# Storing a two-layer MLP's results from feature-major buffers, element by element

**Profile.** One profiled execution on the slowest core, in us unless ns is written; L12 is line 12 of the kernel. 1 busy time (PEld: TensorE's weight loads), 2 busy tenths in 40 slices (PEclk: granted clock), 3 DMA queues, 4 the chain that ended last, 5 costly groups with the idle time before them and its releaser, 6 DMA issues.

```text
span 1212.9 us, 27594 instructions
## 1 busy us (share of the span) xinstructions
PE 1164.7 (96%) x10080; PEld 1090.0 (90%) x10080; DVE 880.5 (73%) x1208; ACT 750.7 (62%) x1296; POOL 737.2 (61%) x546
## 2 busy tenths in 40 slices
PE   0888999999999999999999999999999999999998
PEld 0676789999999999989999998998889988899997
DVE  7769768587795868779586886858778685876442
ACT  1676565665656566566665657666665656656564
POOL 7695656556565655656565565655656565565554
PEclk9999999999999999999999999999999999999999
DMA  5221000000010000001000000000000000000000
GB/s 148 80 95 35 34 2 18 32 17 32 3 46 0 17 32 17 32 0 49 0 17 32 17 32 0 26 23 17 32 17 32 0 17 32 13 0 3 11 1 27
DMA packets 13879, 31.50 MB, mean 26 GB/s; under 512 B 1316, under 2 KB 7586, under 8 KB 13856
## 3 DMA queue, kind: packets, MB, share of 16 engines
q1 hardware_dynamic: 13856, 31.19, 8.1%
HBM read 24.89 MB, written 6.29 MB: 26 GB/s over the span
## 4 chain that ended last, share of the span: by engine, by line
PE 92%; DVE 6%; DMA 1%; issue 1%; ACT 1%; SPq 0%; DVEq 0%
PE h L334 24%; PE h L318 19%; PE acc L376 16%; PE acc L366 13%; PE acc L356 11%; PE acc L347 8%; DVE tap L820 1%; DVE conv L800 1%; DVE g_full L836 1%; DMA x_tile<-in_x 1%; PE acc L414 1%; PE acc L418 0%; DVE pre L827 0%; DVE conv L820 0%; DVE conv_tail L810 0%
## 5 line engine op out<-in xcount | busy, mean ns | idle before, releaser
L1002 POOL TENSOR_TENSOR g_lo<-g_full,g_hi 128x512 fp32r<-128x512 f32 x511 | 691.6, 1354 | 460.3 <-ACT g_hi L601 459.3
L601 ACT ACTIVATE g_hi<-g_full 128x512 fp32r<-128x512 f32 x512 | 322.6, 630 | 113.8 <-PE acc L376 100.9
L840 DVE SCALAR_TENSOR_TENSOR g_full<-pre,h 128x512 f32<-128x512 f32 x256 | 174.1, 680 | 139.0 <-ACT pre L588 138.9
L827 DVE TENSOR_SCALAR pre<-h 128x512 f32<-128x512 f32 x240 | 165.6, 690 | 140.5 <-PE h L334 139.6
L585 ACT ACTIVATE pre<-pre 128x512 f32<-128x512 f32 x240 | 151.8, 633 | 173.5 <-DVE pre L827 171.6
L588 ACT ACTIVATE pre<-h 128x512 f32<-128x512 f32 x256 | 153.4, 599 | 129.8 <-PE h L334 126.6
L318 PE MATMUL h<-feed_hi,in_lo 64*128 64x512 f32 x512 | 205.5, 401 | 5.8 <-DVE g_full L836 2.9
L347 PE MATMUL acc<-g_lo,out_tail 64*128 64x512 f32 x508 | 200.2, 394 | 5.9 <-POOL g_lo L1002 5.9
L334 PE MATMUL h<-feed_hi,in_lo 64*128 64x512 f32 x512 | 204.7, 400 | 0.0
L356 PE MATMUL acc<-g_lo,out_tail 64*128 64x512 f32 x508 | 202.2, 398 | 0.0
L347 PE MATMUL acc<-g_hi,out_tail 64*128 64x512 f32 x508 | 202.1, 398 | 0.0
(11 more groups left out here) (117 smaller groups left out, 3312.6 us busy)
## 6 DMA issues: line engine op xcount, KB each, us to landing
x_tile<-in_x SPq DMA_DIRECT2D x14, 960.0 KB
result<-o_tile SPq DMA_DIRECT2D x16, 384.0 KB, 2.3
stage_out<-in_moe_w_out SPq DMA_DIRECT2D x8, 384.0 KB, 4.7
stage_in<-in_moe_w_in SPq DMA_DIRECT2D x8, 256.0 KB, 3.2
stage_tail<-in_moe_w_in SPq DMA_DIRECT2D x16, 128.0 KB, 3.5
gen<-in_weight_gen SPq DMA_DIRECT2D x16, 112.0 KB, 2.2
x_tile<-in_x SPq DMA_DIRECT2D x1, 768.0 KB
x_tile<-in_x SPq DMA_DIRECT2D x2, 283.5 KB
```

Of the source, the lines that this page charges most:

```text
L601: nc.scalar.activation(g_hi[:, f % RING, :], g_full[:, f % RING, :], ACT.Copy).then_inc(hi_ready, 1)
L827: nc.vector.tensor_scalar(pre[:, f % RING, :], h_bank[f % RING][:, :], 0.0, None, ALU.min).then_inc(min_ready, 1)
L840: nc.vector.scalar_tensor_tensor(out=g_full[:, slot, :], in0=pre[:, slot, :], scalar=1.0, in1=h_bank[slot][:, :], op0=ALU.min, op1=ALU.mul ...
L1002: nc.gpsimd.tensor_tensor(g_lo[:, slot, :], g_full[:, slot, :], g_hi[:, slot, :].bitcast(F32), ALU.subtract).then_inc(lo_ready, 1)
```

**Starting point.**

| | before |
|---|---|
| time, median of 3 runs | 1214.85 us (1214.27 to 1217.87) |
| profiled execution: time / span | 1214.74 / 1212.9 us |
| PE busy | 1164.7 us (96%) |
| DVE / ACT / POOL busy | 880.5 (73%) / 750.7 (62%) / 737.2 us (61%) |
| granted TensorE clock, mean | 0.994 |
| chain that ended last | PE 92%, DVE 6%, DMA 1% |
| DMA packets, bytes | 13,879, 31.50 MB |
| store of a tile (`result<-o_tile`, 384 KB) | 16 times, 2.3 us from issue to landing |

**Reference program.**

```python
w = softmax(weight_gen, axis=-1)                                # [2, 4096, 8 heads, 7 taps]
out = np.einsum('bshk,bskhg->bshg', w, x_windows)               # 7 earlier rows of x, 24 features a head
x = out.reshape(8192, 192)
h = x @ moe_w_in;  g = np.where(h > 0, h, np.exp(np.minimum(h, 0)) - 1);  x = g @ moe_w_out   # 192->2048->192
h = x @ moe2_w_in; g = h * np.clip(h + 3, 0, 6) / 6;            return g @ moe2_w_out         # 192->2048->192
```

**Change tried.** For tiles 0 to 14 the transposes, `copy_o` and SyncE's store are gone. ScalarE issues eight DMAs a tile in `store_z`: four from `z_main` (128 x 128 elements each) and four from `z_tail` (64 x 128). They write to `out_features`, a view of the output in which neighbouring elements of a source row lie 64 x 192 floats apart. `copy_z` (for `z_main`) and `sum_z` (for `z_tail`) wait until all eight stores of the tile before have landed; a memset of `z_tail` raises that semaphore once at the start. The last tile is turned and stored as before.

```diff
+    out_features = out.rearrange("(p r) d -> d r p", r=rows)
...
-                sp.wait_ge(o_ready, 2 * (t + 1))
-                sp.dma_start(out_rows[:, bass.ds(t * tile_rows, tile_rows), :], o_tile[:, :, :]).then_inc(o_stored, 16)
...
+            sp.wait_ge(o_ready, 3)
+            sp.dma_start(out_rows[:, (tiles - 1) * tile_rows:, :], o_tile[:, :, :]).then_inc(o_stored, 16)
+            sp.wait_ge(z_stored, stores * (tiles - 1) + 1)
...
-                phase(c0 + steps // 2, 0, t + 2, 0, 0, (1, 1, t, 1), z_turns(t, 2 * t + 2))
+                phase(c0 + steps // 2, 0, t + 2, 0, 0, (1, 1, t, 1), z_read(t))
...
-            def copy_z(phase_no, acc, part):
+            def copy_z(phase_no, tile, acc, part):
...
+                else:
+                    act.wait_ge(z_stored, stores * tile + 1)
...
+            def store_z(t, part):
                 if part == 0:
+                    act.wait_ge(z_copied, 2 * (t + 1))
+                    for j in range(tile_rows):
+                        act.dma_start(out_features[0:P, t * tile_rows + j, :], z_main[:, j * P:(j + 1) * P],
+                                      allow_slow_non_contiguous=True).then_inc(z_stored, 16)
                 else:
+                    act.wait_ge(z_summed, 2 * (t + 1))
+                    for j in range(tile_rows):
+                        u, c = j // 2, j % 2
+                        act.dma_start(out_features[P:d_model, t * tile_rows + j, :],
+                                      z_tail[u * tail:(u + 1) * tail, c * P:(c + 1) * P],
+                                      allow_slow_non_contiguous=True).then_inc(z_stored, 16)
...
                     if 9 <= f < 11:
-                        copy_o(t, 1, f - 9)
+                        store_z(t, f - 9)
...
             def sum_z(t, acc):
                 dve.wait_ge(z_copied, 2 * t + 1)
+                dve.wait_ge(z_stored, stores * t + 1)
...
+            nc.gpsimd.memset(z_tail[:, :], 0.0).then_inc(z_stored, 1)
```

More of the change, by code:

```diff
@@ L183, in build_program @@
         z_turned = sem("z_turned")
+        z_stored = sem("z_stored")
         o_ready = sem("o_ready")
         o_stored = sem("o_stored")
+        stores = 16 * 2 * tile_rows
         first_late = 4 * (2 * chunks - 2)
@@ L288, in _ @@
                              x_rows[:, bass.ds((t + 3) * tile_rows - halo, halo + tile_rows), :]).then_inc(x_loaded, 16)
-                sp.wait_ge(o_ready, 2 * (t + 1))
-                sp.dma_start(out_rows[:, bass.ds(t * tile_rows, tile_rows), :], o_tile[:, :, :]).then_inc(o_stored, 16)
[L291 to L294, removed]
+            sp.wait_ge(o_ready, 3)
+            sp.dma_start(out_rows[:, (tiles - 1) * tile_rows:, :], o_tile[:, :, :]).then_inc(o_stored, 16)
+            sp.wait_ge(z_stored, stores * (tiles - 1) + 1)
+            sp.wait_ge(o_stored, 16)
         @block.tensor
@@ L535, in x_turns, with z_read @@
                         12: (lambda: turn_half_done(n), lambda: turn_end(x_block, 0, x_turned), None, None)}.get
-            def z_turns(t, n):
-                return {8: (lambda: z_ready_to_turn(t), lambda: turn_begin(z_block, 1),
-                            lambda: turn_half_done(n), lambda: turn_end(z_block, 1, z_turned))}.get
+            def z_read(t):
+                return {8: (lambda: z_ready_to_turn(t), None, None, None)}.get
             pe.wait_ge(id_ready, 1)
@@ L550, in _ @@
                 c0 = steps + t * steps
-                phase(c0, 1, t, 1, 1, (0, 0, t + 1, 0), x_turns(t + 2, 2 * t + 1))
-                phase(c0 + steps // 2, 0, t + 2, 0, 0, (1, 1, t, 1), z_turns(t, 2 * t + 2))
+                phase(c0, 1, t, 1, 1, (0, 0, t + 1, 0), x_turns(t + 2, t + 1))
+                phase(c0 + steps // 2, 0, t + 2, 0, 0, (1, 1, t, 1), z_read(t))
             last_c = steps * (tiles - 1)
@@ L557, in _ @@
             phase(last_c + steps // 2, 1, tiles - 1, 0, 0, (1, 1, tiles - 2, 1),
-                  z_turns(tiles - 2, 2 * (tiles - 2) + 1))
+                  z_read(tiles - 2))
             end_c = last_c + steps
@@ L641, in copy_z, with copy_last @@
                     act.wait_ge(up_main, steps // 2 * phase_no)
+                else:
+                    act.wait_ge(z_stored, stores * tile + 1)
                 src, dst = [(acc_tail[acc][tail:P, :], z_low), (acc_main[acc][:, :], z_main[:, :])][part]
                 nc.scalar.activation(dst, src, ACT.Copy).then_inc(z_copied, 1)
-            def copy_o(t, side, part):
+            def store_z(t, part):
                 if part == 0:
[L648 to L654, removed]
-                else:
-                    dst, src = tail_out(side)
-                nc.scalar.activation(dst, src, ACT.Copy).then_inc(o_ready, 1)
+                    act.wait_ge(z_copied, 2 * (t + 1))
+                    for j in range(tile_rows):
+                        act.dma_start(out_features[0:P, t * tile_rows + j, :], z_main[:, j * P:(j + 1) * P],
+                                      allow_slow_non_contiguous=True).then_inc(z_stored, 16)
+                else:
+                    act.wait_ge(z_summed, 2 * (t + 1))
[4 more added lines that the diff above has]
+                                      allow_slow_non_contiguous=True).then_inc(z_stored, 16)
+            def copy_last():
+                act.wait_ge(z_turned, 2)
+                nc.scalar.activation(o_tile[:, 0:3, 0:P], turned[0][:, 0:3 * P].rearrange("p (j d) -> p j d", d=P),
+                                     ACT.Copy).then_inc(o_ready, 1)
             def phase(q0, c0, tile1, side=None):
@@ L723, in during_l1 @@
                     if 5 <= f < 7:
-                        copy_z(2 * t + 3, 1, f - 5)
+                        copy_z(2 * t + 3, t, 1, f - 5)
                     if 9 <= f < 11:
-                        copy_o(t, 1, f - 9)
+                        store_z(t, f - 9)
                 phase(q0, q0c, None, during_l2)
@@ L745, in during_last @@
                 if 5 <= f < 7:
-                    copy_z(phases - 1, 1, f - 5)
+                    copy_z(phases - 1, tiles - 2, 1, f - 5)
                 if 9 <= f < 11:
-                    copy_o(tiles - 2, 1, f - 9)
+                    store_z(tiles - 2, f - 9)
             phase(last_q, last_q // 2, None, during_last_but_one)
@@ L752, in _ @@
             round_g(last_q + pair - 1, steps - 1, last_q // 2 + steps - 1)
-            copy_z(phases, 0, 0)
-            copy_z(phases, 0, 1)
-            copy_o(tiles - 1, 0, 0)
+            copy_z(phases, tiles - 1, 0, 0)
+            copy_z(phases, tiles - 1, 0, 1)
+            copy_last()
         @block.vector
@@ L982, in _ @@
             sum_z(tiles - 1, 0)
-            dve.wait_ge(z_turned, 2 * tiles)
-            dve.wait_ge(o_stored, 16 * (tiles - 1))
+            dve.wait_ge(z_turned, 2)
             nc.vector.tensor_copy(o_tile[:, 3, 0:P], turned[0][:, 3 * P:4 * P]).then_inc(o_ready, 1)
@@ L1013, in _ @@
                                     base=0, pattern=[[-1, P]], channel_multiplier=1).then_inc(id_ready, 1)
+            pool.wait_ge(id_ready, 1)
+            nc.gpsimd.memset(z_tail[:, :], 0.0).then_inc(z_stored, 1)
             pool.wait_ge(att, 6)
```

**Outcome.** Run time went up by 272.5%.

| | before | after |
|---|---|---|
| time, median of 4 runs | 1214.64 us (1214.27 to 1217.87) | 4525.42 us (4496.63 to 4560.18) |
| ratio of times, 95% interval | | 3.725 (3.695 to 3.755) |
| profiled execution: time / span | 1214.74 / 1212.9 us | 4496.63 / 4494.8 us |
| PE busy | 1164.7 us (96%) | 1232.8 us (27%) |
| granted TensorE clock, mean | 0.994 | 0.635 |

A forecast was written before the change was run, and what follows sets the result against it. TensorE bounds the kernel (96% busy). Adding 15 tiles' longer periods to about 1215 us gave 3,030 us for the drain alone, 3,830 us with ScalarE held; it predicted 3,700 us, 8 times in 10 between 2,300 and 6,200.

The forecast's parts named there:

- One packet a float: Stores of a tile: pieces of four bytes, 98,304 elements a tile, 6,144 for each of 16 DMA engines.
- The DMA engines' price of it as the limit: Draining a tile's stores: each of 16 DMA engines handles 6,144 pieces at 30 ns, 184 us a tile.
- The price of a piece: Tiny store packets: a line through 120 ns (3,072 B) and 56 ns (896 B) leaves about 30 ns at no bytes.
- ScalarE held at the issue: ScalarE might stand still while its queue takes the pieces, stopping round_g and TensorE: period near 246 us, time 3,830 us.
- the case where only the drain counts: Next tile's z_main and z_tail wait for all stores: period at least 184 + 9 = 193 us, time about 3,030 us.
- the case where ScalarE is held as well: ScalarE's hold at the issues adds 62 us to 184 us: period near 246 us, time 3,830 us.
- The period: Loop time per tile: from 71.7 us to at least 193 us, or near 184 + 62 = 246 us with ScalarE held.
- The saving of the transposes: TensorE loses twelve half transposes a tile, about 0.22 us each, priced with overlap at 0.5 us a tile, 7 us in all.
- The way to the other side: DMA engines overlap tiny packets, each under 10 ns; stores fit 62 us, TensorE keeps its saving: 1,208 us; faster by over 0.3%: 0.04.

**Why the prediction was right in direction and short in size.**

The main cause of the outcome: each tile is stored as 98,304 packets of four bytes, and these take 240 to 260 us to drain, against 72 us for all the work of a tile. ScalarE, which issues the stores, stands still meanwhile, 3,297 us in all over 15 tiles, against a loss of 3,282 us between the profiled executions. With SyncE issuing the stores ScalarE was not held, and 2,821 of the 3,311 us of loss stayed: the drain alone costs those, and the hold adds 490. With the same eight DMAs a tile and the same waits, but runs of 512 B in place of single floats, the kernel took 1217.5 us.

- **One packet a float: right. The DMA engines' price of it as the limit: open in part.** The trace counts 1,476,480 packets in the store's queue, which is the number of floats and 16 more for each DMA. With the stores issued from two queues at once a tile still took 237 us, so the limit is shared and lies behind the queues. That it is the engines is not shown; with the same number of packets the price changed from 28 to 79 ns with where they landed, so the landing place has a part in it.
- **The price of a piece: the step that failed.** The prediction drew a line through packets of 3,072 and 896 B and read 30 ns at no bytes, 184 us a tile. The pieces took 36 ns from `z_main` and 45 ns from `z_tail`, some 240 us a tile. Two large sizes could not show this: the price differed with where the pieces land, 28 ns with neighbours 768 B apart, 36 at 49,152 B and 79 at 8 B (there with the partitions' pieces farther apart too). The prediction also took the time that a packet is under way for the time that it costs an engine. In the changed kernel the packets' times add up to 148.8% of the 16 engines' span, about 72 ns a packet, while the drain went at 36 to 45: packets overlap. So 30 ns is far too short for a packet's time, and leaving out the overlap made up for part of it; that it came as near as it did is in part luck.
- **ScalarE held at the issue: right, but hedged.** The prediction put the time between the case where only the drain counts (3,030 us) and the case where ScalarE is held as well (3,830 us). It is held, for all but the last of a tile's eight drains. With the issue moved to SyncE the kernel took 4,036 us in place of 4,525: the first case is real too, and 490 us from the second, not 800.
- **The period: its form was nearly right.** The prediction summed 184 us of hold and 62 us of work up to the next copy. In one period of the trace the hold is 217.9 us and the work from its end to the next copy 62.2 us; the sum left out the 6.2 us from the copy to the first issue, which make it 286.2 us. The hold is shorter than the drain of some 240 us, because the last DMA of a tile drains after its issue is over. With the loop's mean period, 1,215 + 15 x (290 - 71.7) = 4,490 us, against 4,497 in the profiled execution.
- **The saving of the transposes: right, 0.5 us a tile.** With the transposes, the copies behind them and all stores of the first 15 tiles left out the loop's period fell from 71.7 to 71.2 us and the time to 1207.5 us, 0.7% under the kernel before.
- **The way to the other side (pieces under 10 ns each, 1,208 us): did not happen.** 1,207.5 us is what the kernel takes when stores cost nothing at all; the cheapest piece measured took 28 ns. And with runs of 512 B, eight issues of 0.34 or 0.49 us in ScalarE's stream and almost no drain, the time was 1217.5 us: even cheap stores from ScalarE used up the saving.

**What to carry to other kernels.**

Count packets before bytes: a store whose neighbours lie apart at both ends is one packet a float, and here 384 KB so cut took 240 us where whole rows took 2.3 us. A transposition that TensorE does in the shadow of its other work cost, with its copies and store, 0.5 us a tile; to move it into the access pattern of a DMA does not make it free. And an engine that issues DMAs from within its compute stream may be held by them: keep long or many issues on an engine that has nothing else to do, and look at the queue's rows, not at the engine's busy time, to see it.

**What the runs showed of the hardware that was not expected.**

- An issue on ScalarE's queue lasted 0.34 us with 128 packets of 512 B in the DMA and 0.49 us with 64; with 16,384 packets only the first of a tile was that short (0.39 us at the least), and the next ones took 36.8 us, which is read as the time in which the DMA ahead drained: behind a DMA of 8,192 packets an issue took 22.9 us. By that reading the queue takes in about one such DMA ahead of the engines.
- A packet of four bytes cost an engine 28 ns with its neighbours of the same source row 768 B apart, 36 ns at 49,152 B and 79 ns at 8 B, where the pieces of neighbouring partitions lay 1,024 B apart in place of 4 B. Packets from 64 partitions were dearer than those from 128 at 768 B (35 against 28 ns) and 49,152 B (45 against 36 ns), but not at 8 B (73 against 79 ns); why is open.
- After 110 us of idle TensorE came back slower. The timeline of PE in the changed kernel:

```profile
2317.14 0.79 PE L348 MATMUL acc<-g_hi,out_tail 64*128 64x512 f32 x1 [110.12 <-ACT g_hi L601]
...
2319.51 0.62 PE L367 MATMUL acc<-g_hi,out_hi 64*128 64x512 f32 x1
2319.93 0.62 PE L367 MATMUL acc<-g_lo,out_hi 64*128 64x512 f32 x1
...
2321.89 0.39 PE L319 MATMUL h<-feed_hi,in_hi 64*128 64x512 f32 x1
2322.12 0.39 PE L335 MATMUL h<-feed_tail,in_tail_hi 64*128 64x512 f32 x1
```

Matmuls start 0.42 us apart in the rows at 2319 us and 0.23 us apart in the last two. The granted clock is 0.50 from 2318 to 2320 us, the lower of its two levels (1.2 of 2.4 GHz), and 1.00 from 2322 to 2324 us; it was 0.52 over the idle stretch. The mean of 0.635 over the execution goes with such idle stretches, and explains little of the loss: PE's busy time rose by 68 us only, 2% of it.
